# Reordering the steps of a window-attention and mixture-of-experts kernel

## The edit

Each step of the loop now begins on PE with the masks and scores of step G+1, then turns x of step G-2, sums v, turns the probabilities of G, then turns k (in even steps) or q (in odd steps), both two pairs ahead, and ends with the values of G. On ACT the exponentials of G+1 come before the copies of k or q; on DVE the row maxima of G+1 come first, then the copies of the probabilities, then k's copies or sum, then the normalisation of the same step G. At the start the first pair's q is loaded with only the first k beside it, k of pairs 0 and 1 is turned into the probability banks, DVE copies half of the first q, GpSimd (POOL) casts the masks and builds the first window edges, and q of pair 1 is turned ahead of the first masks. The loads are reordered to match. The comparison of slots for the first six tiles moves behind the last step on DVE.

```diff
-            def turned_k(head, odd):
-                return turn_ps[head][odd * D:(odd + 1) * D, 0:K_TOK // 2 * NAT].rearrange(
+            def k_bank(p, head):
+                return (turn_ps if p >= 2 else prob_ps)[head]
+
+            def turned_k(p, head, odd):
+                return k_bank(p, head)[odd * D:(odd + 1) * D, 0:K_TOK // 2 * NAT].rearrange(
                     "d (t T r) -> d T r t", t=K_TOK // 2, T=TILES)
 
             def k_tokens(p, head, odd):
...
                 load_q(sp, 0)
+                sp.wait_ge(q_loaded[0], 16)
+                load_k(sp, 1)
+                load_q(sp, 1)
                 load_v(sp, 0)
-                load_q(sp, 1)
-                load_k(sp, 1)
                 sp.wait_ge(zeros_set, ZEROS_FIRST)
                 load_windows(sp, 0)
-                load_v(sp, 1)
-                load_windows(sp, 1)
-                sp.dma_start(wg[:, :, 0:E], w_gate.rearrange("(c p) e -> p c e", p=P)).then_inc(wg_loaded, 16)
                 for p in range(2, PAIRS):
+                    sp.wait_ge(k_turned, 2 * p - 2)
+                    load_k(sp, p)
+                    if p >= 3:
+                        sp.wait_ge(v_folded, 3 * p - 8)
+                    load_v(sp, p - 1)
                     sp.wait_ge(q_turned, 2 * p - 2)
                     load_q(sp, p)
-                    sp.wait_ge(k_turned, 2 * p - 2)
-                    load_k(sp, p)
-                    sp.wait_ge(v_folded, 3 * p - 5)
-                    load_v(sp, p)
                     if p >= 3:
                         sp.wait_ge(pv_done, 2 * p - 4)
-                        load_windows(sp, p - 1)
+                    load_windows(sp, p - 1)
+                    if p == 2:
+                        sp.dma_start(wg[:, :, 0:E], w_gate.rearrange("(c p) e -> p c e", p=P)).then_inc(wg_loaded, 16)
+                sp.wait_ge(v_folded, 3 * PAIRS - 8)
+                load_v(sp, PAIRS - 1)
                 sp.wait_ge(pv_done, STEPS - 4)
                 load_windows(sp, PAIRS - 1)
...
+                pool.wait_ge(pool_set, POOL_CONSTS)
+                pool.tensor_copy(both[:], both32[:]).then_inc(mask_cast, 1)
+                pool.tensor_copy(mask[:], mask32[:].unsqueeze(1).to_broadcast([P, TB, KEYS])).then_inc(mask_cast, 1)
+                pool.wait_ge(mask_cast, 2)
+                pool.tensor_copy(mask[64:96, 0, SUMS:CORE], outside[64:96, :]).then_inc(mask_cast, 1)
+                pool.tensor_copy(mask[96:P, TB - 1, KEYS - EDGE:KEYS], outside[96:P, :]).then_inc(mask_cast, 1)
+                pool.wait_ge(mask_cast, 4)
...
+                edges(0)
                 fold_values(0)
...
                 for p in range(1, PAIRS):
                     if p + 1 < PAIRS:
-                        fold_values(p + 1)
+                        edges(p + 1)
                     spread_vsum(p)
                     if p + 1 < PAIRS:
-                        edges(p + 1)
                         summaries(p + 1)
+                        fold_values(p + 1)
                     if p == 3:
                         pool.memset(xg[:], 0.0).then_inc(xg_cleared, 1)
...
                 copy_q(0, 0)
-                copy_q(0, 1)
                 copy_odd_k(0, 0)
                 copy_odd_k(0, 1)
                 copy_q(1, 0)
                 copy_q(1, 1)
                 exps(0, 0)
                 exps(0, 1)
+                copy_vsum(0)
                 copy_odd_k(1, 0)
                 copy_odd_k(1, 1)
-                copy_vsum(0)
                 for G in range(STEPS):
                     pair, half = divmod(G, 2)
-                    if half == 1 and pair + 2 < PAIRS:
-                        copy_q(pair + 2, 0)
-                        copy_q(pair + 2, 1)
-                    if half == 0 and 1 <= pair < PAIRS - 1:
-                        copy_odd_k(pair + 1, 0)
-                        copy_odd_k(pair + 1, 1)
                     if G >= 2:
                         copy_x(G - 2)
                     if half == 1 and pair + 1 < PAIRS:
@@ -722,6 +731,12 @@
                     if G + 1 < STEPS:
                         exps(G + 1, 0)
                         exps(G + 1, 1)
+                    if half == 0 and pair + 2 < PAIRS:
+                        copy_odd_k(pair + 2, 0)
...
+                def copy_first_q():
+                    dve.wait_ge(q_turned, 2)
+                    for odd in range(2):
+                        dve.tensor_scalar(q_tokens(0, 1, odd), turned_q(1, odd), SCALE, None, ALU.mult
+                                          ).then_inc(first_q_copied, 1)
 
                 def copy_even_k(p):
                     for head in range(2):
                         dve.wait_ge(k_turned, 2 * p + head + 1)
                         if p >= 2:
...
 
+                copy_first_q()
                 copy_even_k(0)
                 sum_k(0)
-                window_edges(dve, 0)
                 dve.wait_ge(ksum_ready, 1)
                 window_summaries(dve, 0)
-                copy_even_k(1)
                 row_max(0, 0)
                 row_max(0, 1)
+                copy_even_k(1)
                 sum_k(1)
                 for G in range(STEPS):
                     pair, half = divmod(G, 2)
-                    if G >= 1:
-                        guard(G - 1)
-                        invert(G - 1)
-                        norm(G - 1)
-                    if half == 0 and 1 <= pair < PAIRS - 1:
-                        copy_even_k(pair + 1)
-                    copy_probs(G, 0)
-                    copy_probs(G, 1)
-                    if half == 0 and 1 <= pair < PAIRS - 1:
-                        sum_k(pair + 1)
                     if G + 1 < STEPS:
                         row_max(G + 1, 0)
                         row_max(G + 1, 1)
+                    copy_probs(G, 0)
+                    copy_probs(G, 1)
+                    if half == 0 and pair + 2 < PAIRS:
+                        copy_even_k(pair + 2)
+                    if half == 1 and pair + 2 < PAIRS:
+                        sum_k(pair + 2)
+                    guard(G)
+                    invert(G)
+                    norm(G)
                     if G == 11:
                         dve.wait_ge(route_set, 2 + ROUTE_CONSTS)
                         dve.tensor_copy(parts[:, :, 1], row_number[:, 0:1].to_broadcast([P, NT])
@@ -933,11 +945,8 @@
                         dve.wait_ge(queue_done, 1)
                         link(dve.tensor_tensor(at[:, 0:TB], lg_of(turn_ps[1]), chosen[:, 0:TB], ALU.mult))
                         dve.tensor_reduce(position[:, 0:TB], at[:, 0:TB], AX.X, ALU.add).then_inc(position_ready, 1)
-                        dve.wait_ge(position_ready, 1)
-                        hots(range(0, TB))
-                guard(LAST)
-                invert(LAST)
-                norm(LAST)
+                dve.wait_ge(position_ready, 1)
+                hots(range(0, TB))
 
                 dve.wait_ge(x_turned, LAST + 1)
...
                     pe.wait_ge(k_loaded[p % 2], p // 2 * 16 + 16)
-                    pe.wait_ge(q_copied, 4 * p + 2 * head + 2)
...
+                    else:
+                        pe.wait_ge(even_k_copied, h + 3)
+                        pe.wait_ge(odd_k_copied, h + 3)
...
                     turn_q(0, head)
                 for head in range(2):
                     turn_k(0, head)
+                pe.wait_ge(q_copied, 2)
+                turn_q(1, 0)
+                pe.wait_ge(first_q_copied, 2)
+                turn_q(1, 1)
                 pe.wait_ge(mask_cast, 4)
                 masks(0)
-                for head in range(2):
-                    pe.wait_ge(even_k_copied, head + 1)
-                    pe.wait_ge(odd_k_copied, head + 1)
-                    turn_q(1, head)
                 pe.wait_ge(zeros_set, ZEROS_FIRST)
                 pe.wait_ge(kwin_built, 3)
                 scores(0)
                 for head in range(2):
+                    pe.wait_ge(even_k_copied, head + 1)
+                    pe.wait_ge(odd_k_copied, head + 1)
                     turn_k(1, head)
-                pe.wait_ge(even_k_copied, 4)
-                pe.wait_ge(odd_k_copied, 4)
+                pe.wait_ge(q_copied, 6)
                 pe.wait_ge(route_set, 2)
                 sum_v(0)
                 for G in range(STEPS):
                     pair, half = divmod(G, 2)
-                    if G >= 3:
-                        pe.wait_ge(x_copied, G - 2)
-                    if half == 0 and 1 <= pair < PAIRS - 1:
-                        turn_k(pair + 1, 0)
-                        pe.wait_ge(vsum_copied, pair + 1)
-                        turn_k(pair + 1, 1)
-                    if half == 1 and pair + 2 < PAIRS:
-                        turn_q(pair + 2, 0)
-                        pe.wait_ge(even_k_copied, 2 * pair + 4)
-                        pe.wait_ge(odd_k_copied, 2 * pair + 4)
-                        if pair == 0:
-                            pe.wait_ge(vsum_copied, 1)
-                        if G == 11:
```

(77 more changed lines are left out.)

## What the kernel has to compute

```python
# attention: q, k, v of shape (2, 8, 768, 64)
k_sum = k.reshape(B, H, nb, 32, D).max(axis=3)       # 24 block summaries per head
v_sum = v.reshape(B, H, nb, 32, D).mean(axis=3)
scores_l = q @ k.T / 8, kept where |i - j| < 16, else -1e9
scores_s = q @ k_sum.T / 8 + log(32)
a = softmax(concat(scores_l, scores_s)); x = a @ concat(v, v_sum)
# MoE on x (1536, 512): 8 experts of width 1024, each token to its first argmax
h = relu(x_e @ w1[e]); out[token] = gate * (h @ w2[e])
```

## The kernel as it stood

| what | before |
|---|---|
| median of 3 runs | 233.58 us (231.36 to 234.15) |
| the profiled execution | 232.76 us; its span 230.9 us |
| busy over the span: PE, DVE, ACT, POOL | 191.7, 120.4, 107.8, 75.9 us |
| 36 to 60 us, busy: PE, DVE, ACT | 20.28, 16.07, 17.62 us of 24 us |
| DMA busy share, 0 to 23 us | 1.05 (209 GB/s) |
| granted TensorE clock, 36 to 102 us | 1.00 |

### Profiler output for the unedited kernel

The page is one execution under the profiler, slowest core; times in us unless marked ns, Lnnn a source line. Parts: engine busy times, 40 slices in busy tenths (PEclk is TensorE's granted clock), DMA queues, the critical chain, the costliest instruction groups (busy, mean ns, idle before and its releaser), DMA issues.

```text
span 230.9 us, 4960 instructions
## 1 busy us (share of the span) xinstructions
PE 191.7 (83%) x1765; PEld 163.2 (71%) x1765; DVE 120.4 (52%) x268; ACT 107.8 (47%) x240; POOL 75.9 (33%) x143
## 2 busy tenths in 40 slices
PE   0656897988979897876269999999999999999980
PEld 0544685766657685745249998889998889998860
DVE  4253595958668488847585558503459303461000
ACT  2544657777775756420363358314359114451110
POOL 7404966446454433003627000113600114500112
PEclk9995899999999999995557999999999999999995
DMA  6999647487765239991879982851742111400111
GB/s 171 234 181 252 182 92 215 103 208 173 175 187 122 49 84 339 384 363 30 313 257 350 409 307 97 248 207 50 246 163 91 45 45 45 136 0 3 45 45 45
DMA packets 35061, 38.62 MB, mean 167 GB/s; under 512 B 20128, under 2 KB 23712, under 8 KB 35040
## 3 DMA queue, kind: packets, MB, share of 16 engines
q1 hardware_dynamic: 33152, 32.44, 49.1%
q0 software_dynamic: 1680, 5.51, 6.8%
q10 hardware_dynamic: 208, 0.39, 0.6%
HBM read 29.68 MB, written 8.65 MB: 166 GB/s over the span
## 4 chain that ended last, share of the span: by engine, by line
PE 59%; ACT 15%; DVE 10%; issue 8%; DMA 5%; POOL 0%; POOLq 0%; DVEq 0%
PE h_ps L1303 22%; PE y_ps L1317 21%; ACT prob L677 6%; ACT qt L655 6%; PE score_ps L1064 4%; DVE nmax L834 3%; DMA qn<-in_q 3%; ACT kwin L662 2%; DMA xg<-x_rows,gather_idx 2%; PE x_ps L1279 2%; DVE ksum L826 1%; PE turn_ps L1047 1%; PE prob_ps L1075 1%; DVE hot L894 1%; DMA out<-y,scatter_idx 1%
## 5 line engine op out<-in xcount | busy, mean ns | idle before, releaser
L677 ACT ACTIVATE prob<-score_ps,nmax 128x118 f32<-128x118 f32 x96 | 25.8, 368 | 22.9 <-DVE nmax L834 22.9
L1010 DVE SCALAR_TENSOR_TENSOR h_lo<-h_ps,h_hi 128x384 fp32r<-128x384 f32 x24 | 13.3, 554 | 40.6 <-ACT h_hi L764 40.6
L629 POOL DMA_INDIRECT out<-y,scatter_idx x9 | 9.0, 997 | 77.1 <-ACT y L773 77.1
L1303 PE MATMUL h_ps<-x_hi,w_hi 128*128 128x384 f32 x96 | 31.8, 342 | 0.7 <-ACT x_hi L757 0.7
L1303 PE MATMUL h_ps<-x_hi,w_lo 128*128 128x384 f32 x96 | 31.6, 340 | 0.0
L1303 PE MATMUL h_ps<-x_lo,w_hi 128*128 128x384 f32 x96 | 31.6, 340 | 0.0
L1317 PE MATMUL y_ps<-w_hi,h_hi 128*128 128x512 f32 x72 | 28.2, 392 | 0.0
L1317 PE MATMUL y_ps<-w_hi,h_lo 128*128 128x512 f32 x72 | 28.0, 390 | 0.0
L1317 PE MATMUL y_ps<-w_lo,h_hi 128*128 128x512 f32 x72 | 28.0, 389 | 0.0
L764 ACT ACTIVATE h_hi<-h_ps 128x384 fp32r<-128x384 f32 x24 | 11.8, 492 | 27.7 <-PE h_ps L1303 27.7
L834 DVE TENSOR_REDUCE nmax<-score_ps 128x3 f32<-128x354 f32 x32 | 15.3, 520 | 14.7 <-PE score_ps L1064 14.7
(11 more groups left out here) (171 smaller groups left out, 344.4 us busy)
## 6 DMA issues: line engine op xcount, KB each, us to landing
w_raw<-in_moe_w SPq DMA_DIRECT2D x24, 512.0 KB, 4.8
qn<-in_q SPq DMA_DIRECT2D x8, 384.0 KB, 3.9
vn<-in_v SPq DMA_DIRECT2D x8, 384.0 KB, 5.6
out<-zeros SPq DMA_DIRECT2D x1, 3072.0 KB, 14.7
vwin<-in_v SPq DMA_DIRECT2D x16, 176.0 KB
kn<-in_k SPq DMA_DIRECT2D x7, 384.0 KB, 5.1
x_rows<-x_tok SPq DMA_DIRECT2D x1, 1536.0 KB, 6.1
vwin<-in_v SPq DMA_DIRECT2D x16, 82.5 KB
```

The lines of the kernel that those rows point to most:

```text
L677: last = act.activation(prob[G % 2][h][:, i, :], bank[:, i * KEYS:(i + 1) * KEYS], ACT.Exp, bias=nmax[G % 2][:, h, i:i + 1])
L1010: dve.scalar_tensor_tensor(out=h_lo[:, g, :], in0=h_ps[g % 2][:, 0:CAP], scalar=0.0, in1=h_hi[:, g, :].bitcast(F32), op0=ALU.max, op1=ALU. ...
L1303: last = pe.matmul(h_ps[g % 2][:, 0:CAP], a[:, c, g * P:(g + 1) * P], b[:, c, :], start=at == 0, stop=at == DC * 3 - 1)
```

## On the chip

New time over old: 0.945, so faster.

The changed kernel takes 219.72 us (median of 4 runs, 218.34 to 221.38) against 233.83 us (4 runs) before: a ratio of 0.945, with a 95% interval of 0.939 to 0.952. (Ratios and intervals here are those of the comparison of fast runs, and so differ a little from the quotient of the two medians, which is 0.940.) The profiled execution took 218.34 us, its span 216.6 us, 14.3 us under the span before.

A forecast was written before the change was run, and what follows sets the result against it. The prediction took the order of work in the attention loop, with no engine full, as the bound. Loop -6 us, start -6 us and slot comparison -1 us sum to -13 us, or 220.5 us, range 215 to 228.

The forecast's parts named there:

- Where the kernel was bound: Attention loop: no engine full, order sets the time; even step 4.22 us nearly unbroken TensorE work, odd 5.93 us, held by q's copies.
- The size of the loop's gain: Attention loop: steps fall from 5.11 us to an estimated 4.6 us, about -6 us over twelve steps.
- The wait of the values: Attention loop: values wait for the copied probabilities; with the sum of v it lifts a step from 4.22 to 4.6 us.
- The start: Before the loop: scores of step 2 come at about 22 us instead of 28.41 us, -6 us.
- its three reasons: Start: loading less at first, copying q on two engines and dropping the wait for k of pair 1, together -6 us.
- Loading less at first: Start: the first q takes 5.78 us beside four other loads; fewer loads share the start's -6 us.
- The dropped wait for k of pair 1: Ahead of the loop: a 3.37 us wait on the chain goes away, part of the start's -6 us.
- The copying of the first q on two engines: Start: q copied on two engines, part of the start's -6 us; no size of its own.
- The slot comparison: Between two steps: 1.47 us on the chain moves into idle time of VectorE, -1 us.
- The other side: Loop closes at 5.1 us a step through VectorE's order, later loads eat the start's gain: 234 us; no chance of its own.
- The rest: After the attention loop: the expert stage keeps its time.

## Looking back

### Why the prediction came true

Predicted were 220.5 us; measured were 219.72 us. The main cause is the order inside the attention loop, which now keeps TensorE without a wait: 24.00 us busy of 24 (36 to 60 us) against 20.28 us before, a pair of steps in 8.48 us against 10.15 us. With the old start put back, and the new loop kept, the kernel took 224.23 us against 233.2 us before, and the twelve steps from the values of step 1 to those of step 13 took 53.32 us against 61.35 us; the new start brings the rest. That the total came within 0.8 us is in part luck: measured between the values of steps 1 and 13, the start gave 1.0 us less than forecast and the twelve steps 1.3 us more, and what stood behind both sizes was not quite what the forecast named.

- *Where the kernel was bound.* The forecast read an even step of 4.22 us as nearly unbroken TensorE work and the odd one of 5.93 us as held up by ScalarE's copies of q and by the maxima and exponentials behind them. That was right: in an odd step TensorE waited 0.37 us for the exponentials and twice 0.46 us for the copies of q. With only the copies put back ahead of the exponentials the kernel took 241.3 us, and TensorE waited 1.93 us for the exponentials before the masks of the next step; with only the scores put back behind the turnings (and the maxima behind the copies of the probabilities) it took 256.08 us. In both, TensorE was also granted 0.50 for a part of the loop, so not all of the loss is waiting. Each is slower than the old kernel: the scores at the head of the step and the exponentials ahead of the copies work only together, as each engine takes its instructions in order.
- *The size of the loop's gain.* Forecast were 4.6 us a step, with 0.4 us for the sum of v and a wait of the values for the copied probabilities, -6 us over twelve steps. Measured were 4.07 us for an even and 4.41 us for an odd step, and -7.3 us from the values of step 1 to those of step 13 (-8.2 us by the scores). The wait of the values was the mis-sized term: it doesn't occur in the steady steps, since VectorE copies the probabilities (1.01 us) while TensorE turns k or q, and it does, with 0.41 or 0.42 us, in the steps from 12 on that turn neither. Over all twelve the average was 4.50 us (54.04 us), near the 4.6 us for another reason: one of them holds 1.93 us of the router's logits, as it did before, and one a new wait of 0.67 us for v.
- *The start.* Forecast was -6 us, the scores of step 2 at about 22 us; they start at 21.60 us (-6.7 us; by the start of the values of step 1 it is -5.0 us). The size was about right, its three reasons were not all. Loading less at first let TensorE start on the first q at 5.94 us instead of 6.73 us, but did not bring the first scores forward: 12.87 us against 13.07 us before, and 12.40 us when the old loads were put back alone. The new loads count all the same, 225.38 us with the old ones, because k of pair 2 is issued earlier: without that TensorE waits 3.71 us for it. The dropped wait for k of pair 1 was named rightly: put back alone it made 223.27 us, with 4.08 us of waiting. Both undone together gave 224.23 us, so they guard the same stretch: either one undone costs about as much as both, and only the two together bring the gain. The copying of the first q on two engines, the third reason, stayed in when both were undone, and the values of step 1 then started at 29.58 us against 29.11 us before: by itself it brought nothing.
- *What the forecast left out at the start* is TensorE's clock. In the kernel before it was granted 0.50 from 18 to 24 us, behind a pause, and the scores of step 1 took 1.46 us; after the change they take 0.84 us. The stretch from the sum of v over masks, probabilities and scores to the next maxima took 4.2 us before; how much of the start's gain is the clock's was not measured by itself.
- *The slot comparison*, forecast at -1 us by moving 1.47 us of VectorE work into idle time: from the values of step 13 to those of step 15 the change gave 1.2 us, and the trace with it put back shows the values of step 15 coming 1.1 us further behind those of step 14, the median (219.58 us) does not. Its size stays open.
- *The other side*, a loop closed at 5.1 us a step by VectorE, with norm ahead of the next maxima, did not come up: the maxima start within 0.9 us of the scores' start. VectorE is busy 21.50 of the 24 us. The later loads of v took little from the start's gain, the 0.67 us above.
- *The rest.* From the values of step 15 to the end the kernel takes 131.1 us against 131.9 us: the routing and the experts keep their time, as forecast.

### What to carry to other kernels

In a pipeline over several in-order engines, put the instruction that starts the longest round trip (here scores, maxima, exponentials) at the head of the step on every engine that it passes, and fill the trip with work that depends on nothing in it; moving it on some of the engines alone can be worse than not moving it at all. The bound of such a reorder can be read before it is made, from a stretch in which the limiting engine already runs without a wait. At a start, ask of each load which instruction would wait for it: several waits that hold up the same stretch cost only once, and mending one of them alone can bring next to nothing. Here, in the new loop, the kernel took 224.23 us with neither mended, 223.27 us with the new loads alone, 225.38 us with the dropped wait alone, and 219.72 us with both.

### What the hardware showed

A pause of TensorE can cost twice. With the old loads the granted clock was 0.50 behind a wait of 3.71 us, as it had been for a few us ahead of it, and the stretch from the turning of k of pair 2 to the masks of step 3 took 9.87 us (22.12 to 31.99 us) against 6.84 us (18.16 to 25.00 us) in the changed kernel, in which it waits 1.22 us besides. Shorter waits came with it too: with the scores put back behind the turnings, TensorE waited 0.69 and 0.79 us in a step and nowhere longer than 1.15 us in the two steps ahead, was granted 0.50 from 53 to 55 us, and took 1.53 us to turn the probabilities instead of 0.87 us. And before its first recorded fall the granted clock reads 1.00, also in stretches in which 24 score matmuls take 1.46 us instead of 0.84 us: in the kernel with the wait for k of pair 1 put back it reads 1.00 from 14 to 26 us, and the scores at 13.64 and 22.06 us are slow. There the length of equal matmuls tells the level more surely than that row.
